# One stacked float32r product for the attention sinks, and the reciprocals taken a step earlier

## The chip, the cores and the metric

The kernel runs on one core of a Trainium2 chip. The metric is the device time of one execution in microseconds (us), as the median over several runs. The engines are named as in the profile: PE is the matrix engine (PEld its weight loads), DVE the vector engine, ACT the scalar engine, POOL the GpSimd engine, SP the engine whose queue issues most DMAs.

## What is computed

A sliding-window attention with four "sink" keys feeds two mixture-of-experts layers. The change touches the attention alone.

```
B, H, S, D = q.shape                       # 4, 8, 768, 64
scores = q @ k.T / sqrt(D)
keep = (key < n_sink) | (0 <= query - key < window)      # n_sink 4, window 128
a = exp(where(keep, scores, -1e9) - max)
a = a / (sum(a) + 1e-9)
x = (a @ v)                                # rows of 8 heads x 64 = 512
x = moe(x, w_gate, w1, w2)                 # top-1 of 8 experts, twice
x = moe2(x, modality, w_gate2, bias, w1, w2)
```

## The kernel before

**Tiling.** A block is 128 queries of one batch with all 8 heads; there are 6 blocks in each of 4 batches, 24 in all. A block's own keys and those of the block before it make the window; the 4 sink keys are held beside them. A block is done in 4 steps, one for each pair of heads, so the attention has 96 steps, and block g has the steps 4g to 4g+3. The text numbers the steps of a block 0 to 3 and lets the next block go on with 4, 5, 6.

**The pipeline of a step.** `scores` (PE) multiplies queries and keys into `s_ps` with a high and a low part of the keys; `highest` (DVE, L515) takes the negated maxima; `exps` (ACT, L425) writes `probs` and the row sums `sums`; `turn` (PE, L317) transposes `probs`; `out_T` copies the transposed pair to `probsT` (L230; ACT for the even steps, DVE for the odd ones); `weigh` (PE, L339) multiplies it with the values into `o_ps`. Step s on PE holds scores(s), weigh(s-2) and turn(s-1) in that order. Beside it, `round_parts` (ACT, L415 and L416) and `split_q` (DVE, L507, on partitions 64 to 127) and `split_k` (POOL, L610) prepare the high and low parts of queries and keys three or four steps ahead.

**The sinks.** Once the four pairs of a block have their exponentials, POOL gathers the 8 x 4 sink probabilities in `psink` (L604), PE transposes them (L325), ACT copies them to `sinkT` (L441), and PE multiplies `sinkT` with the sink rows of the values, `vsink`, a block-diagonal 32 x 512 matrix for each batch, into `o_ps` (L348). This plain float32 product stands behind weigh(3) and completes the block (`out_ready`). DVE then multiplies `o_ps` with the reciprocals `rsum` of the sums into `xrow` (`normalise`, L527, L529, L535, in step 5, behind highest(5)), and weigh(4), which overwrites `o_ps`, waits for that. The rest of the block's way is `turn_x`, `gate`, `choose` (DVE, L633 to L642, in step 4), `rank`, `seat` and an indirect DMA of POOL that scatters the rows to the experts' buckets.

**What sets the order.** Every engine has its own instruction stream, emitted by the same walk over the steps; semaphores alone tie the engines to each other. The first block and the end are written out, the steps of batches 1 to 3 are a loop. Late in the attention the first expert's weights are loaded into `staging` and split by ACT (L718), POOL and DVE (L724).

The lines that matter most:

```
            if k == PAIRS - 1:
                pe.wait_ge(sink_ready, b * NBLK + (g + 1))
...
            if s % 4 == 1 and has(b, s - 2):
                normalise((s - 2) // 4, b)
            if has(b, s + 3):
                split_q(s + 3, b)
            if has(b, s - 1):
                out_T(s - 1, b)
```

Of the kernel before, what the change touches and what calls it, by code (L numbers as in the profile page):

```python
# [18 lines left out]
ALU = mybir.AluOpType  # L19
ACT = mybir.ActivationFunctionType  # L20
AX = mybir.AxisListType
F32 = mybir.dt.float32
# [4 lines left out]
P = 128  # L27
# [85 lines left out]
def attention(nc, block, sb, ps, sem, cst, dram, stream, carry):  # L113
# [7 lines left out]
    values = sb("values", [P, NBLK, D], F32)  # L121
    vsink = sb("vsink", [H * NSINK, B, D], F32)
    probs = sb("probs", [P, 2, H, KEYS], F32)
    psink = sb("psink", [P, H, NSINK], F32)
    sums = sb("sums", [P, 2, H], F32)
# [3 lines left out]
    probsT = sb("probsT", [P, 2, 2, 2, P], F32)  # L129
    sinkT = sb("sinkT", [H * NSINK, P], F32)  # L130
    xrow = sb("xrow", [P, 2, ROW], F32)
# [22 lines left out]
    m_ps = ps("attn_misc", [P, 512], F32)  # L154
    sink_ps, logit_ps, rank_ps, total_ps = (m_ps[0:H * NSINK, 0:P], m_ps[:, 128:136], m_ps[:, 136:144],
                                            m_ps[:, 144:152])

    raw_loaded = [sem("raw_loaded_even"), sem("raw_loaded_odd")]
# [12 lines left out]
    pv_done = sem("pv_done")  # L171
    sink_turned = sem("sink_turned")
    sink_gathered = sem("sink_gathered")
    sink_ready = sem("sink_ready")
# [62 lines left out]
    def _(sp):  # L237
# [24 lines left out]
        for h in range(H):  # L262
            sp.dma_start(vsink[h * NSINK:(h + 1) * NSINK, :, h * DH:(h + 1) * DH],
                         dram["vsink"][h * NSINK:(h + 1) * NSINK]).then_inc(small_loaded, 16)
        for i in range(2, NBLK):
# [12 lines left out]
    def _(pe):  # L278
# [24 lines left out]
        def turn(j, b):  # L303
            i, k, g = of(j)
            pe.wait_ge(probs_ready, b * STEPS + (j + 1))
            bank = t_ps[(5 * g + [0, 1, 3, 4][k]) % 2]
            if k == 3:
                if has(b, 4 * g - 1):
                    pe.wait_ge(xT_ready, b * NBLK + g)
            elif k == 2:  # L310
                pair_out(4 * g + 1, b)
            elif has(b, 4 * g - 2 + k):
                pair_out(4 * g - 2 + k, b)
            for hh in range(2):
                for c in range(1 if i == 0 else 0, 2):
                    at = (2 * hh + c) * P
                    mm = pe.transpose(bank[:, at:at + P], probs[:, g % 2, 2 * k + hh, c * SIDE:c * SIDE + P], ident)  # L317
            mm.then_inc(turned, 1)
            if k == PAIRS - 1:
                if has(b, 4 * g - 1):  # L320
                    pe.wait_ge(sink_ready, b * NBLK + g)
                if has(b, 4 * g - 1):
                    pe.wait_ge(logits_out, b * NBLK + g)
                pe.wait_ge(sink_gathered, b * NBLK + (g + 1))
                pe.transpose(sink_ps, psink[:, :, :].rearrange("p h n -> p (h n)"), ident).then_inc(sink_turned, 1)  # L325

        def weigh(j, b):
# [16 lines left out]
            if k == PAIRS - 1:  # L344
                if isinstance(b, int) and b == 0:
                    pe.wait_ge(small_loaded, 16 * (4 + H))
                bb = b + g // NBLK
                pe.matmul(o_ps[:, :], sinkT[:, :], vsink[:, bass.ds(bb, 1), :].rearrange("p a n -> p (a n)"),  # L348
                          start=False, stop=True, skip_group_check=True).then_inc(out_ready, 1)
# [55 lines left out]
    def _(act):  # L405
# [24 lines left out]
        def out_T(j, b):  # L430
# [6 lines left out]
            if k == PAIRS - 1:  # L437
                act.wait_ge(sink_turned, b * NBLK + (g + 1))
                if has(b, 4 * g - 1):
                    act.wait_ge(out_ready, b * NBLK + g)  # L440
                nc.scalar.copy(sinkT[:, :], sink_ps).then_inc(sink_ready, 1)  # L441

        def step(s, b):
# [4 lines left out]
            if has(b, s + 4):  # L448
                round_parts(s + 4, b)
            if s % 4 == 2 and has(b, s - 3):  # L450
                g = (s - 3) // 4
# [25 lines left out]
    def _(dve):  # L477
# [3 lines left out]
        def prepare_gate():  # L481
# [3 lines left out]
            nc.vector.tensor_copy(before, cst("before")).then_inc(setup, 1)  # L485
            dve.wait_ge(small_loaded, 16 * (4 + H))
            nc.vector.tensor_copy(modalf[:, :], modal[:, :].rearrange("p (g w) -> p g w", w=2)[:, :, 0])\
# [30 lines left out]
        def out_T(j, b):  # L518
            if j % 2:
                dve.wait_ge(turned, b * STEPS + (j + 1))  # L520
                if has(b, j - 2):
                    dve.wait_ge(pv_done, b * STEPS + (j - 1))
                pair_copy(nc.vector.tensor_copy, j).then_inc(pT_dve, 1)

        def normalise(g, b):
            dve.wait_ge(probs_ready, b * STEPS + 4 * g + 4)
            nc.vector.tensor_scalar(denom[:, :], sums[:, g % 2, :], 1e-9, None, ALU.add).then_inc(norm_own, 1)  # L527
            dve.wait_ge(norm_own, b * 2 * NBLK + (2 * g + 1))
            nc.vector.reciprocal(rsum[:, :], denom[:, :]).then_inc(norm_own, 1)  # L529
            dve.wait_ge(norm_own, b * 2 * NBLK + (2 * g + 2))  # L530
            dve.wait_ge(out_ready, b * NBLK + (g + 1))
# [22 lines left out]
        def step(s, b):  # L554
# [6 lines left out]
            if has(b, s - 1):  # L561
                out_T(s - 1, b)
            if s == 4 and isinstance(b, int) and b == 0:
                prepare_gate()
# [22 lines left out]
    def _(pool):  # L587
        nc.gpsimd.memset(dram["zeros"], 0.0).then_inc(dram["zeros_ready"], 1)
        nc.gpsimd.memset(vsink[:, :, :], 0.0).then_inc(vsink_zero, 1)

# [7 lines left out]
        def gather_sinks(g, b):  # L598
# [4 lines left out]
            pool.sem_inc(pool_steps, 1)  # L603
            nc.gpsimd.tensor_copy(psink[:, :, :], probs[:, g % 2, :, P:SIDE]).then_inc(sink_gathered, 1)  # L604

# [789 lines left out]
```

## Time and profile before

| | |
|---|---|
| time, median of 3 runs | 1090.52 us (1090.51 to 1090.9) |
| the profiled execution | 1095.37 us, of which 1093.8 us lie between the first and the last instruction (the span) |
| busy share of the span | PE 94%, PEld 78%, DVE 48%, ACT 46%, POOL 24% |
| mean granted TensorE clock | 0.96 |
| attention | from the first scores at 12.72 us to the last sink product at 295.48 us |

The shares are means over stages with different limits. A timeline row gives the start, the duration, the engine, the line and the operation; a bracket at its end gives the idle time of the engine ahead of it and who ended it. A run of equal operations can be merged in one row (x8).

### The profile page before, as it was taken

To read this page: it belongs to the slowest core of one execution; us is meant where nothing else is said; L and a number is where in the kernel's file an instruction comes from. 1 tells how busy PE (TensorE), PEld (TensorE's weight loads), DVE (VectorE), ACT (ScalarE), POOL (GpSimd) and SP (SyncE) were. 2 spreads that over 40 slices of the span, in tenths; PEclk is the share of its full clock that TensorE was granted. 3 is DMA by queue.
4 is the path that set the end of the run, shared out by engine and by line. 5 is a ranking of instruction groups with operands and counts; after the bars stand their busy time and mean duration, and the time that the engine had idled before them with its cause. 6 is when DMAs were issued, how large, how long until landed. Compare 5 with 4: busy or idle time off the path is not lost. (4 is left out here: it accounts for less than half of the span.)

```text
span 1093.8 us, 23696 instructions
## 1 busy us (share of the span) xinstructions
PE 1025.9 (94%) x5796; PEld 851.0 (78%) x5797; DVE 519.7 (48%) x1510; ACT 497.9 (46%) x1258; POOL 264.0 (24%) x359
## 2 busy tenths in 40 slices
PE   7999999999759999999999999948999999999996
PEld 5887888878647888888887888737888888888884
DVE  4877767777746363265353663464311133111132
ACT  4777767777515443355352552414322243222242
POOL 3343433333630111113111111111211112111121
PEclk8999989999869999999999999979999999999998
DMA  6334333345139151153233551016511115111110
GB/s 222 128 132 164 128 139 143 117 168 191 59 119 334 44 190 40 40 182 123 102 116 112 187 186 40 30 45 251 187 43 46 42 53 176 49 39 49 39 39 3
DMA packets 45123, 122.88 MB, mean 112 GB/s; under 512 B 6060, under 2 KB 6940, under 8 KB 42016
## 3 DMA queue, kind: packets, MB, share of 16 engines
q1 hardware_dynamic: 36064, 99.44, 26.4%
q0 software_dynamic: 8880, 22.43, 5.8%
q10 hardware_dynamic: 144, 0.60, 0.1%
q8 instruction: 15, 0.25, 0.1%
q14 instruction: 20, 0.16, 0.0%
HBM read 98.86 MB, written 25.46 MB: 114 GB/s over the span
## 5 line engine op out<-in xcount | busy, mean ns | idle before, releaser
L866 PE MATMUL h_ps<-slots,xhi 128*128 (+1 forms) x440 | 181.1, 412 | 5.3 <-DVE xlo L1018 4.9
L866 PE MATMUL y_ps<-slots,hThi 128*128 x440 | 181.3, 412 | 3.9 <-DVE hTlo L1074 3.9
L868 PE MATMUL y_ps<-slots,hTlo 128*128 x440 | 174.9, 397 | 0.0
L867 PE MATMUL y_ps<-slots,hThi 128*128 x440 | 174.6, 397 | 0.0
L867 PE MATMUL h_ps<-slots,xhi 128*128 (+1 forms) x440 | 173.7, 395 | 0.0
L868 PE MATMUL h_ps<-slots,xlo 128*128 (+1 forms) x440 | 173.3, 394 | 0.0
L1074 DVE TENSOR_TENSOR hTlo<-hT_ps,hThi 128x512 fp32r<-128x512 f32 x110 | 70.9, 686 | 179.7 <-ACT hThi L997 179.5
L1018 DVE TENSOR_TENSOR xlo<-x_ps,xhi 128x512 fp32r<-128x512 f32 x57 | 39.4, 691 | 240.0 <-ACT xhi L972 238.7
L966 ACT ACTIVATE hid<-h_ps 128x512 f32<-128x512 f32 x110 | 65.9, 599 | 192.1 <-PE h_ps L868 192.1
L992 ACT ACTIVATE yrow<-y_ps,paybuf 128x512 f32<-128x512 f32 x55 | 37.9, 689 | 218.2 <-PE y_ps L868 218.2
L339 PE MATMUL attn_out<-values,probsT 128*128 128x64 f32 x704 | 100.3, 287 | 8.6 <-DVE probsT L230 5.1
L724 DVE TENSOR_TENSOR slots<-staging,slots 128x1024 f32 x88 | 105.0, 1255 | 6.4 <-ACT slots L718 3.9
L339 PEld LDWEIGHTS attn_out<-values,probsT 128*128 128x128 f32 x704 | 93.5, 204 | 15.8 <-DVE probsT L230 9.3
L610 POOL TENSOR_TENSOR k_lo<-raw,k_hi 128x264 fp32r<-128x264 f32 x96 | 73.6, 767 | 127.6 <-ACT k_hi L416 126.0
L866 PEld LDWEIGHTS h_ps<-slots,xhi 128*128 128x128 f32 x440 | 82.8, 188 | 22.6 <-issue 4.8
L866 PEld LDWEIGHTS y_ps<-slots,hThi 128*128 128x128 f32 x440 | 83.3, 189 | 20.6 <-issue 4.4
L868 PEld LDWEIGHTS y_ps<-slots,hTlo 128*128 128x128 f32 x440 | 83.1, 189 | 19.7
L868 PEld LDWEIGHTS h_ps<-slots,xlo 128*128 128x128 f32 x440 | 82.7, 188 | 20.0
L867 PEld LDWEIGHTS y_ps<-slots,hThi 128*128 128x128 f32 x440 | 83.2, 189 | 16.4
L867 PEld LDWEIGHTS h_ps<-slots,xhi 128*128 128x128 f32 x440 | 82.9, 188 | 15.9
L718 ACT CAST slots<-staging 128x1024 f32 (+1 forms) x96 | 94.4, 1057 | 0.3 <-DMA staging<-in_w 0.3
L1106 POOL DMA_INDIRECT bucket<-leaving,position x28 | 33.0, 1179 | 239.2 <-DVE yrow L1066 161.1
(173 smaller groups left out, 1721.0 us busy)
## 6 DMA issues: line engine op xcount, KB each, us to landing
staging<-in_w SPq DMA_DIRECT2D x48, 1024.0 KB, 6.7
raw<-in_qk SPq DMA_DIRECT2D x24, 1040.0 KB, 4.9
xin<-bucket SPq DMA_DIRECT2D x57, 256.0 KB, 2.7
values<-in_v SPq DMA_DIRECT2D x24, 256.0 KB, 5.0
bucket<-zeros POOLq DMA_DIRECT2D x10, 264.0 KB, 2.3
bucket<-zeros SPq DMA_DIRECT2D x6, 264.0 KB, 2.1
paybuf<-bucket POOLq DMA_DIRECT2D x55, 8.0 KB, 2.2
consts<-in_consts ACTq DMA_DIRECT2D x1, 584.0 KB, 7.0
```

The costliest lines, as they stand in the source:

```text
L339: mm = pe.matmul(o_ps[:, h * DH:(h + 1) * DH], probsT[:, j % 2, hh, c, :], values[:, key_block(i, c), h * DH:(h + 1) * DH], start=(h == 0 ...
L610: nc.gpsimd.tensor_tensor(keys_lo, keys, keys_hi.bitcast(F32), ALU.subtract).then_inc(k_split, 1)
L718: nc.scalar.copy(self.piece(slot, 0, k), self.staging[:, k, :]).then_inc(self.hi[k // 4], 1)
L724: tensor_tensor(self.piece(slot, 1, k), self.staging[:, k, :], self.piece(slot, 0, k).bitcast(F32), ALU.subtract).then_inc(self.lo[0 if k ...
L866: pe.matmul(out, lhs_hi[:, c, :], hi, start=(start and k == 0), stop=False, skip_group_check=True)
L867: pe.matmul(out, lhs_hi[:, c, :], lo, start=False, stop=False, skip_group_check=True)
L868: mm = pe.matmul(out, lhs_lo[:, c, :], hi, start=False, stop=(stop and k == len(chunks) - 1), skip_group_check=True)
L966: nc.scalar.activation(hid[:, half * 512:(half + 1) * 512], h_ps[:, half, :], ACT.Relu)\
L992: nc.scalar.activation(yrow[:, 0:D], y_ps[:, :], ACT.Copy, scale=paybuf[:, 1:2]).then_inc(y_kept, 1)
L1018: nc.vector.tensor_tensor(xlo[:, :, :].rearrange("p c n -> p (c n)"), x_ps[:, :], xhi[:, :, :].rearrange("p c n -> p (c n)").bitcast(F32), ...
L1074: nc.vector.tensor_tensor(hTlo[:, half * 4:half * 4 + 4, :].rearrange("p c n -> p (c n)"), hT_ps[:, half, :], hThi[:, half * 4:half * 4 + ...
L1106: pool.indirect_dma_start(out=target, out_offset=where, in_=rows[:, 0:width], in_offset=None, bounds_check=last_row, oob_is_err=False).the ...
```

## The change

The sink product becomes one float32r product over 96 rows. Its three groups of 32 rows hold: the rounded sink probabilities against the rounded sink values (low), the rest of the probabilities against the rounded values (mid), the rounded probabilities against the rest of the values (top). To that end POOL gathers the sinks three times over, ACT's copy rounds all 96 rows, and DVE overwrites the middle group with the difference. The sink values are loaded into a stretch of `staging` and split once, in step 2 of the first block: two copies on ACT, one subtraction on DVE. Besides, the two small operations that invert the sums move out of `normalise` into `invert_sums`, one step ahead.

```diff
-    vsink = sb("vsink", [H * NSINK, B, D], F32)
+    vsink = sb("vsink", [3 * H * NSINK, B, D], F32R)
-    psink = sb("psink", [P, H, NSINK], F32)
+    psink = sb("psink", [P, 3, H, NSINK], F32)
-    sinkT = sb("sinkT", [H * NSINK, P], F32)
+    sinkT = sb("sinkT", [3 * H * NSINK, P], F32R)
...
+    low, mid, top = (slice(i * H * NSINK, (i + 1) * H * NSINK) for i in range(3))
+    vsink_raw = stream.staging[low, 0:2, :].rearrange("p a (b n) -> p (a b) n", b=2)
...
-                pe.transpose(sink_ps, psink[:, :, :].rearrange("p h n -> p (h n)"), ident).then_inc(sink_turned, 1)
+                pe.transpose(sink_ps, psink[:, :, :, :].rearrange("p r h n -> p (r h n)"), ident)\
+                  .then_inc(sink_turned, 1)
...
                 if isinstance(b, int) and b == 0:
-                    pe.wait_ge(small_loaded, 16 * (4 + H))
+                    pe.wait_ge(vsink_split, 1)
...
-                nc.scalar.copy(sinkT[:, :], sink_ps).then_inc(sink_ready, 1)
+                nc.scalar.copy(sinkT[:, :], sink_ps).then_inc(sink_hi, 1)
...
+            if isinstance(b, int) and b == 0 and s == 2:
+                act.wait_ge(vsink_loaded, 16 * H)
+                for rows in (low, mid):
+                    last = nc.scalar.copy(vsink[rows, :, :], vsink_raw)
+                last.then_inc(vsink_hi, 1)
...
                 pair_copy(nc.vector.tensor_copy, j).then_inc(pT_dve, 1)
-
-        def normalise(g, b):
+            if j % 4 == PAIRS - 1:
+                g = j // 4
+                dve.wait_ge(sink_hi, b * NBLK + (g + 1))
+                nc.vector.tensor_tensor(sinkT[mid, :], sink_ps[mid], sinkT[mid, :].bitcast(F32), ALU.subtract)\
+                  .then_inc(sink_ready, 1)
+
+        def invert_sums(g, b):
             dve.wait_ge(probs_ready, b * STEPS + 4 * g + 4)
             nc.vector.tensor_scalar(denom[:, :], sums[:, g % 2, :], 1e-9, None, ALU.add).then_inc(norm_own, 1)
             dve.wait_ge(norm_own, b * 2 * NBLK + (2 * g + 1))
             nc.vector.reciprocal(rsum[:, :], denom[:, :]).then_inc(norm_own, 1)
+
+        def normalise(g, b):
...
+            if s % 4 == 0 and has(b, s - 1):
+                invert_sums((s - 1) // 4, b)
+            if s == 2 and isinstance(b, int) and b == 0:
+                dve.wait_ge(vsink_hi, 1)
+                nc.vector.tensor_tensor(vsink[top, :, :], vsink_raw, vsink[low, :, :].bitcast(F32), ALU.subtract)\
+                  .then_inc(vsink_split, 1)
...
-            nc.gpsimd.tensor_copy(psink[:, :, :], probs[:, g % 2, :, P:SIDE]).then_inc(sink_gathered, 1)
+            nc.gpsimd.tensor_copy(psink[:, :, :, :], probs[:, g % 2, :, P:SIDE].unsqueeze(1)
+                                  .broadcast_to([P, 3, H, NSINK])).then_inc(sink_gathered, 1)
```

DVE in steps 4 and 5 of a block, from the copy of the last pair (L230) to the multiplication into `xrow` (L535), before:

```order
L230 COPY probsT<-turned 128x512 [waits pv_done,turned]
L633 TENSOR_REDUCE gate_small<-attn_logits 128x1 [waits logits_out]
L635 TENSOR_SCALAR gate_small<-gate_small 128x1 [waits choice_own]
L637 SCALAR_TENSOR_TENSOR score<-attn_logits,gate_small,consts 128x8
L640 TENSOR_REDUCE gate_small<-score 128x1 [waits choice_own]
L642 TENSOR_SCALAR onehot<-score,gate_small 128x8 [waits choice_own]
L515 TENSOR_REDUCE nmax<-scores 128x2 [waits scores_ready]
L527 TENSOR_SCALAR denom<-sums 128x8 [waits probs_ready]
L529 RECIPROCAL rsum<-denom 128x8 [waits norm_own]
L535 TENSOR_TENSOR xrow<-attn_out,rsum 128x512 [waits out_ready,norm_own]
```

The same stretch of DVE with the change (L236 is the copy, L527 there is `highest`, L554 the multiplication):

```order
L236 COPY probsT<-turned 128x512 [waits pv_done,turned]
L539 TENSOR_TENSOR sinkT<-attn_misc,sinkT 32x128 [waits sink_hi]
L544 TENSOR_SCALAR denom<-sums 128x8 [waits probs_ready]
L546 RECIPROCAL rsum<-denom 128x8 [waits norm_own]
L659 TENSOR_REDUCE gate_small<-attn_logits 128x1 [waits logits_out]
L661 TENSOR_SCALAR gate_small<-gate_small 128x1 [waits choice_own]
L663 SCALAR_TENSOR_TENSOR score<-attn_logits,gate_small,consts 128x8
L666 TENSOR_REDUCE gate_small<-score 128x1 [waits choice_own]
L668 TENSOR_SCALAR onehot<-score,gate_small 128x8 [waits choice_own]
L527 TENSOR_REDUCE nmax<-scores 128x2 [waits scores_ready]
L554 TENSOR_TENSOR xrow<-attn_out,rsum 128x512 [waits out_ready,norm_own]
```

A subtraction is new behind the copy, and the two inverting operations now stand ahead of `choose` and not behind `highest`.

ACT in steps 2 and 3 of the first block, from the exponentials of step 2 to those of step 3, before:

```order
L425 ACTIVATE probs,sums<-scores,nmax 128x132 [waits max_ready]
L425 ACTIVATE probs,sums<-scores,nmax 128x132
L415 ACTIVATE q_parts<-raw 128x256
L416 CAST k_hi<-raw 128x2x132
L230 COPY probsT<-turned 128x2x128 [waits pv_done,turned]
L425 ACTIVATE probs,sums<-scores,nmax 128x132 [waits max_ready]
```

With the change:

```order
L432 ACTIVATE probs,sums<-scores,nmax 128x132 [waits max_ready]
L432 ACTIVATE probs,sums<-scores,nmax 128x132
L422 ACTIVATE q_parts<-raw 128x256
L423 CAST k_hi<-raw 128x2x132
L460 CAST vsink<-staging 32x2048 [waits vsink_loaded]
L460 CAST vsink<-staging 32x2048
L236 COPY probsT<-turned 128x2x128 [waits pv_done,turned]
L432 ACTIVATE probs,sums<-scores,nmax 128x132 [waits max_ready]
```

Two copies of 2048 elements stand ahead of the copy of pair 2. DVE in the same place, from the second `split_q` of the walk to the `split_q` behind highest(3), with the change (before, it is the same without L586):

```order
L519 SCALAR_TENSOR_TENSOR q_parts<-raw,q_parts 64x256 [waits q_rounded]
L527 TENSOR_REDUCE nmax<-scores 128x2 [waits scores_ready]
L519 SCALAR_TENSOR_TENSOR q_parts<-raw,q_parts 64x256 [waits q_rounded]
L236 COPY probsT<-turned 128x2x128 [waits turned]
L586 TENSOR_TENSOR vsink<-staging,vsink 32x2048 [waits vsink_hi]
L527 TENSOR_REDUCE nmax<-scores 128x2 [waits scores_ready]
L519 SCALAR_TENSOR_TENSOR q_parts<-raw,q_parts 64x256 [waits q_rounded]
```

Highest(3) now stands behind a subtraction that waits for both copies of ACT.

## Rows read from the trace of the kernel before

**Rows 1.** Busy time by engine in two stretches, with clock and DMA share.

```profile
core 0: us, PE busy (x) PEld busy (x) DVE busy (x) ACT busy (x) POOL busy (x), PEclk, DMA share, GB/s
100.00:150.00 50.00, 48.51 (x381) 42.63 (x380) 38.26 (x113) 35.50 (x134) 18.65 (x27) 0.97 0.39 136
104.00:108.00 4.00, 4.00 (x22) 3.47 (x21) 2.46 (x6) 2.53 (x10) 0.23 (x1) 0.57 0.66 266
```

**Rows 2.** Timeline of steps 4 and 5 of one block of the loop.

```profile
239.79 0.70 DVE L515 TENSOR_REDUCE nmax<-scores 128x2 f32<-128x520 f32 x1 [1.26 <-PE scores L295]
...
240.14 0.21 POOL L604 COPY psink<-probs 128x32 f32<-128x32 f32 x1
...
240.49 0.74 POOL L610 TENSOR_TENSOR k_lo<-raw,k_hi 128x264 fp32r<-128x264 f32 x1
240.52 0.99 DVE L507 SCALAR_TENSOR_TENSOR q_parts<-raw,q_parts 64x256 fp32r<-64x256 f32 x1
...
241.54 0.69 DVE L230 COPY probsT<-turned 128x512 f32<-128x512 f32 x1
...
242.29 1.10 PE L339 MATMUL attn_out<-values,probsT 128*128 128x64 f32 x8 [0.44 <-DVE probsT L230]
...
242.53 0.22 DVE L637 SCALAR_TENSOR_TENSOR score<-attn_logits,gate_small,consts 128x8 f32<-128x8 f32 x1
...
243.13 0.74 POOL L610 TENSOR_TENSOR k_lo<-raw,k_hi 128x264 fp32r<-128x264 f32 x1 [1.91 <-ACT k_hi L416]
...
243.32 1.12 PE L348 MATMUL attn_out<-vsink,sinkT 32*128 x2
243.73 0.17 DVE L527 TENSOR_SCALAR denom<-sums 128x8 f32<-128x8 f32 x1
...
244.38 0.66 PE L317 MATMUL turned<-consts,probs 128*128 128x128 f32 x4
244.48 0.69 DVE L535 TENSOR_TENSOR xrow<-attn_out,rsum 128x512 f32<-128x512 f32 x1 [0.34 <-PE attn_out L348]
...
245.72 0.55 PE L339 MATMUL attn_out<-values,probsT 128*128 128x64 f32 x3
```

**Rows 3.** Timeline of the expert stage, float32r products of 512 columns.

```profile
420.41 0.40 PE L866 MATMUL y_ps<-slots,hThi 128*128 x1
420.64 0.40 PE L867 MATMUL y_ps<-slots,hThi 128*128 x1
```

**Rows 4.** Timeline of step 4 of another block, DVE and POOL.

```profile
113.41 0.42 DVE L507 SCALAR_TENSOR_TENSOR q_parts<-raw,q_parts 64x256 fp32r<-64x256 f32 x1
113.44 0.99 POOL L610 TENSOR_TENSOR k_lo<-raw,k_hi 128x264 fp32r<-128x264 f32 x1 [0.19 <-ACT k_hi L416]
```

**Rows 5.** Timeline of the first block.

```profile
19.59 0.43 DVE L515 TENSOR_REDUCE nmax<-scores 128x2 f32<-128x264 f32 x1 [0.68 <-PE scores L295]
...
20.86 0.37 ACT L230 COPY probsT<-turned 128x256 f32<-128x256 f32 x1 [1.75 <-PE turned L317]
...
21.13 0.38 ACT L425 ACTIVATE probs<-scores,nmax 128x132 f32<-128x132 f32 x1
...
21.74 0.21 ACT L425 ACTIVATION_READ_ACCUMULATOR probs<-scores,nmax 128x1 f32 x1
...
22.63 0.39 PE L317 MATMUL turned<-consts,probs 128*128 128x128 f32 x2
...
27.62 0.69 DVE L535 TENSOR_TENSOR xrow<-attn_out,rsum 128x512 f32<-128x512 f32 x1
...
28.54 0.63 PE L339 MATMUL attn_out<-values,probsT 128*128 128x64 f32 x4 [1.26 <-DVE xrow L539]
```

**Rows 6.** Groups by line and shape, first 420 us: copies and subtractions of 1024 elements.

```profile
L724 DVE TENSOR_TENSOR slots<-staging,slots 128x1024 f32 x16 | 19.5, 1277 | 1.3 <-ACT slots L718 1.0 <-issue 0.4
...
L718 ACT CAST slots<-staging 128x1024 f32 x16 | 15.6, 1060 | 0.0
```

**Rows 7.** Timeline of DVE in the last blocks.

```profile
268.99 0.69 DVE L535 TENSOR_TENSOR xrow<-attn_out,rsum 128x512 f32<-128x512 f32 x1 [1.68 <-DMA bucket<-xrow,position]
...
291.76 7.83 DVE L637 SCALAR_TENSOR_TENSOR score<-attn_logits,gate_small,consts 128x8 f32<-128x8 f32 x1
```

More of the change, by code:

```diff
@@ L154, in attention @@
     m_ps = ps("attn_misc", [P, 512], F32)
-    sink_ps, logit_ps, rank_ps, total_ps = (m_ps[0:H * NSINK, 0:P], m_ps[:, 128:136], m_ps[:, 136:144],
+    sink_ps, logit_ps, rank_ps, total_ps = (m_ps[0:3 * H * NSINK, 0:P], m_ps[:, 128:136], m_ps[:, 136:144],
                                             m_ps[:, 144:152])
+    low, mid, top = (slice(i * H * NSINK, (i + 1) * H * NSINK) for i in range(3))
+    vsink_raw = stream.staging[low, 0:2, :].rearrange("p a (b n) -> p (a b) n", b=2)
     raw_loaded = [sem("raw_loaded_even"), sem("raw_loaded_odd")]
@@ L172, in attention @@
     sink_turned = sem("sink_turned")
+    sink_hi = sem("sink_hi")
+    vsink_loaded = sem("vsink_loaded")
+    vsink_hi = sem("vsink_hi")
+    vsink_split = sem("vsink_split")
     sink_gathered = sem("sink_gathered")
@@ L262, in _ @@
         for h in range(H):
-            sp.dma_start(vsink[h * NSINK:(h + 1) * NSINK, :, h * DH:(h + 1) * DH],
-                         dram["vsink"][h * NSINK:(h + 1) * NSINK]).then_inc(small_loaded, 16)
+            sp.dma_start(vsink_raw[h * NSINK:(h + 1) * NSINK, :, h * DH:(h + 1) * DH],
+                         dram["vsink"][h * NSINK:(h + 1) * NSINK]).then_inc(vsink_loaded, 16)
         for i in range(2, NBLK):
@@ L485, in prepare_gate @@
             nc.vector.tensor_copy(before, cst("before")).then_inc(setup, 1)
-            dve.wait_ge(small_loaded, 16 * (4 + H))
+            dve.wait_ge(small_loaded, 16 * 4)
             nc.vector.tensor_copy(modalf[:, :], modal[:, :].rearrange("p (g w) -> p g w", w=2)[:, :, 0])\
@@ L588, in _ @@
         nc.gpsimd.memset(dram["zeros"], 0.0).then_inc(dram["zeros_ready"], 1)
-        nc.gpsimd.memset(vsink[:, :, :], 0.0).then_inc(vsink_zero, 1)
+        nc.gpsimd.memset(vsink_raw, 0.0).then_inc(vsink_zero, 1)
         def scatter(g, b):
```

## The prediction, made before the result was known

> **What bounds the kernel now.** I read the busy shares by stretch first, then the timeline of a block, then the timeline of the start and of the end. The change touches the attention only, so the question is what ends last there. Over 50 us of the loop PE is busy for 48.51, DVE for 38.26 and ACT for 35.50 [rows 1]: PE is next to full, and nothing else is. But a busy PE is no proof, so the block's timeline decides [rows 2]. The reader should follow two handovers in it. First, weigh(3) starts at 242.29 after an idle 0.44, and DVE's copy of pair 3, which ends at 242.23, lets it go. That copy is late because split_q ahead of it took 0.99. Second, the sink product runs from 243.32 until turn(4) starts at 244.38, that is 1.06 us; DVE has its reciprocal ready at about 244.14, waits another 0.34 for the product, and multiplies at 244.48; weigh(4) follows at 245.72. So PE and DVE take turns in steps 4 and 5, and neither has much to spare. In the rest of the block PE leads: highest(4) waited 1.26 for the scores.
>
> **What the change does to a block, on PE.** The sink product falls from 1.06 us to one float32r pass. Such products of 512 columns start 0.23 us apart in the experts [rows 3]; with 96 rows there is none in this trace, so the bounds are 0.23 and 1.06, and I take 0.25, since it is the same type and the same number of columns. That takes 0.81 off PE. Against it, weigh(3) now waits for `sink_ready` from DVE's new subtraction, which stands behind the copy. For its length, a DVE operation on 8 elements takes 0.17 and one on 512 takes 0.69 [rows 2]; these are the bounds, and the line between them gives 0.29 for 128 elements. An operation on other partitions than the one ahead starts 0.03 after it ends (split_q at 240.52 after 240.49, the copy at 241.54 after 241.51). So weigh(3) starts 0.32 later, and what is queued behind it on PE (the sink product, turn(4), scores(6)) shifts with it. PE's own order thus brings weigh(4) forward by 0.81 - 0.32 = 0.49, to 245.23.
>
> **The same block on DVE.** The two inverting operations, 0.41 from denom's start at 243.73 to 244.14, only change place in the same stretch, so they cost and save nothing by the sum: they lie between the copy of pair 3 and the multiplication either way. What is left is the subtraction, 0.32. DVE was ready for the multiplication at 244.14, so it is ready at 244.46, about where it multiplies today (244.48). Weigh(4) follows the start of a multiplication by 0.92 where it waits for one (27.62 to 28.54 [rows 5]), so it starts at 245.38, 0.34 earlier than now. DVE would therefore end last, by a little. Between 0.34 and PE's 0.49 I take 0.4 us a block, the lower half of the span, since DVE's end is the later one. The move itself is worth nothing in this sum; with the shorter product it only keeps the 0.41 from standing directly ahead of a multiplication that no longer waits. From weigh(4) to the next highest(4) PE leads as before, and DVE waits there.
>
> The remaining edits of a block are hidden. POOL gathers 96 elements for 32: 0.21 now [rows 2], at most three times that, and PE turns the sinks only behind turn(3). ACT's copy has the same length in columns, and DVE reaches the subtraction well after it. The wider weight loads run beside other products.
>
> **How many blocks.** Of 24 I count 17 that gain, those of rows 2 and of rows 4 alike. The first is the start, below. The first blocks of batches 1 to 3 have shorter products on PE, so DVE is nearer to being late; for want of a row I give them nothing. The last three gain nothing either: there the multiplication waits 1.68 for the scatter DMA of two blocks earlier, and DVE's `choose` lies 7.83 us behind POOL's weight splits [rows 7]. 17 x 0.4 = 6.8 us.
>
> **What the change adds at the start.** ACT copies 2048 elements twice in step 2. A copy of 1024 takes 1.06 [rows 6], so one lies between 1.06 and 2.12; I take 2.0, near proportion. ACT stood idle for 1.75 ahead of 20.86 [rows 5], that is from 19.11; the copies fill 19.1 to 23.1. The loads that they wait for are small and were issued long before. DVE, which reached the place earlier, waits for both and then subtracts 2048 elements; 1024 take 1.28, so 1.28 to 2.55, and I take 2.3. It is done at 25.4. Highest(3), which started at 19.59, is queued behind it: 25.4 to 25.8. The exponentials of step 3 then take 0.82 (21.13 to 21.95), and turn(3) starts near 26.7 and not at 22.63: 4.1 us late. Nothing later takes this up, since the first weigh(4), at 28.54, waits 1.26 for DVE already and DVE's chain is the one that is late. The bounds are 0, if some slack of the start hides it, and the 5.8 by which highest(3) itself is late. I take 4.1.
>
> **The sum.** -6.8 + 4.1 = -2.7 us: the profiled execution, 1095.37, becomes 1092.7, and the median, which lies 4.85 lower at 1090.52, becomes 1087.8.
>
> **A lock between DVE and POOL.** In the block of rows 2, split_q starts 0.03 after POOL's split_k and takes 0.99, until shortly after that ends; in another block it starts 0.03 ahead of it and takes 0.42, and POOL's takes 0.99 [rows 4]. So whoever comes second stands still, and the order is settled by hundredths of a microsecond. This decides two rivals. The Trainium skill, in "SBUF — State Buffer", section "Who interferes with whom", says the same in general: a vector operation with two SBUF inputs and a GpSimd one that reads SBUF exclude each other, in order of issue. Both groups of rows agree with it. By that page the new subtraction, with one input in PSUM, is free of the lock, while the two-input operation of `choose` is not, which speaks against the change through the first rival.
>
> **Rival 1, slower: choose falls behind POOL.** L637 starts at 242.53 today, 0.60 ahead of POOL's next split_k at 243.13 [rows 2]. The subtraction and the moved operations push it back by 0.32 + 0.41 = 0.73 less what they overlap, to 243.2 or a little later, so it could find POOL running and stand until 243.87. It would end some 0.4 late, highest(5) and the multiplication with it, and weigh(4) would come near 245.8, 0.06 later than now. The point of decision is a shift of L637 by more than 0.60. In all 17 blocks this is +1.0, with the start +5.1: 1095.6. A late multiplication, however, gives ACT and POOL time and can turn the race of the next block, so half the blocks is likelier: 17 x 0.17 = 2.9 gained, 1091.7.
>
> **Rival 2, faster: split_q wins its race.** If POOL's longer gather or the new rhythm lets split_k come 0.05 later, split_q takes 0.42, the copy of pair 3 ends some 0.45 earlier, and the 0.44 of waiting goes. By the timelines about half of the 17 blocks now look like rows 2 and the others like rows 4. If 8 turn round this is another 3.6 us: 1084.2; with PE's 0.49 as well, 1082.7. Against it: `split_k` follows ACT's k_hi, which the change doesn't move.
>
> **Rival 3: the start is hidden**, through slack that I don't see: 1083.7. **Rival 4: the clock.** In 4 us the mean granted clock was 0.57 [rows 1], so it was at its lower level for about 3.4 of them, right after a sink product; that costs at most half, 1.7 us. PE will idle for 0.75 ahead of weigh(3) in place of 0.44, but the low-row product is gone; two falls more or fewer are 3 us either way: 1084.5 or 1091.
>
> **Chances.** The forecast 0.40, rival 1 0.27, rival 2 0.20, rival 3 0.05, rival 4 0.08. A measurement of this kernel tells 0.2% from no change, 2.2 us: faster is below 1088.3, slower above 1092.7. The forecast's own range is 1086 to 1090 (0.34 to 0.49 a block, 3.5 to 5 at the start), a little over half of it faster, the rest the same. Rival 1 is same or slower, even chances. Rivals 2 and 3 are faster, rival 4 is spread. Faster 0.48, same 0.31, slower 0.21. The range runs from 1081 (rival 2 and some luck with the clock) to 1095 (most of rival 1).
>
> **What would show it.** Sink product to turn(4): 0.25 us, or the first term is wrong. The subtraction 0.29 long, weigh(3) 0.3 later behind the copy. Steady blocks 0.4 us shorter. Weigh(4) waiting briefly for the multiplication. L637 at 0.22 us, or rival 1 has come; split_q at 0.99 in about half of the blocks, or rival 2 has. Turn(3) of the first block near 26.7. The forecast is wrong above all if either race turns in most blocks, or if the first weigh(4) comes less than 3 us late.

## The result, and the profile after

The changed kernel takes 1081.46 us as the median of 5 runs (1079.78 to 1083.84), against 1090.52 for the kernel before (5 runs, 1089.1 to 1091.63): a ratio of 0.9919, 95% interval 0.9901 to 0.9938. The profiled execution after took 1083.08 us, with a span of 1081.5 and a mean clock of 0.968. The forecast was 1087.8. Its sign held; it was 6.3 us short. The time lies at the lower end of the stated range of 1081 to 1095, and below the forecast's own 1086 to 1090.

The windows of the loop after answer to [rows 1] (columns as there).

```profile
100.00:150.00 50.00, 47.20 (x407) 43.50 (x404) 40.64 (x123) 37.95 (x141) 22.06 (x29) 1.00 0.41 143
104.00:108.00 4.00, 3.56 (x30) 3.29 (x31) 3.73 (x13) 2.91 (x12) 0.79 (x1) 1.00 0.75 262
```

PE is busy for 47.2 of 50 us and not 48.5, with more instructions done (407 for 381), and DVE for 40.6 and not 38.3. DVE has come closer to being the bound. The clock in the second window is 1.00, where it was 0.57.

The timeline after of steps 4 and 5 of a block of the loop answers to [rows 2].

```profile
123.14 0.70 DVE L527 TENSOR_REDUCE nmax<-scores 128x2 f32<-128x520 f32 x1 [1.23 <-PE scores L301]
...
123.88 0.42 DVE L519 SCALAR_TENSOR_TENSOR q_parts<-raw,q_parts 64x256 fp32r<-64x256 f32 x1
123.92 0.98 POOL L636 TENSOR_TENSOR k_lo<-raw,k_hi 128x264 fp32r<-128x264 f32 x1
...
125.15 0.28 DVE L539 TENSOR_TENSOR sinkT<-attn_misc,sinkT 32x128 fp32r<-32x128 f32 x1
...
125.58 1.08 PE L346 MATMUL attn_out<-values,probsT 128*128 128x64 f32 x8 [0.38 <-DVE sinkT L539]
...
126.45 0.23 DVE L668 TENSOR_SCALAR onehot<-score,gate_small 128x8 bf16<-128x8 f32 x1
126.46 0.48 PE L355 MATMUL attn_out<-vsink,sinkT 96*128 x1
126.50 0.79 POOL L636 TENSOR_TENSOR k_lo<-raw,k_hi 128x264 fp32r<-128x264 f32 x1 [1.59 <-ACT k_hi L423]
...
126.78 0.60 PE L323 MATMUL turned<-consts,probs 128*128 128x128 f32 x4
...
127.33 0.68 DVE L554 TENSOR_TENSOR xrow<-attn_out,rsum 128x512 f32<-128x512 f32 x1
...
128.24 0.52 PE L346 MATMUL attn_out<-values,probsT 128*128 128x64 f32 x3
```

The reader should see three things. From sink product to turn(4) it is now 0.32 us (126.46 to 126.78). Weigh(3) waits 0.38 for the new subtraction.
In other blocks that second race goes the other way. The timeline of such a block, and of the `split_q` behind highest(2) that comes after it:

```profile
169.30 0.83 DVE L668 TENSOR_SCALAR onehot<-score,gate_small 128x8 bf16<-128x8 f32 x1
...
169.35 0.75 POOL L636 TENSOR_TENSOR k_lo<-raw,k_hi 128x264 fp32r<-128x264 f32 x1 [1.59 <-ACT k_hi L423]
...
172.70 0.75 POOL L636 TENSOR_TENSOR k_lo<-raw,k_hi 128x264 fp32r<-128x264 f32 x1 [2.60 <-ACT k_hi L423]
172.75 0.99 DVE L519 SCALAR_TENSOR_TENSOR q_parts<-raw,q_parts 64x256 fp32r<-64x256 f32 x1
```

`onehot` is recorded from 169.30 to 170.13, that is until POOL is done at 170.10: 0.83 for 0.23. Its recorded start is 0.05 ahead of POOL's here too; the difference is a matter of thousandths. Over the loop it takes 0.23 wherever it starts 0.049 or more ahead, and 0.72 to 0.83 in the nine blocks where it starts 0.048 or less ahead, or later than POOL. The multiplication comes 0.6 later, and then `split_q` meets POOL as well and stands for 0.99.

The start after, which answers to [rows 5]:

```profile
18.84 3.81 ACT L460 CAST vsink<-staging 32x2048 fp32r<-32x2048 f32 x2
...
22.68 2.28 DVE L586 TENSOR_TENSOR vsink<-staging,vsink 32x2048 fp32r<-32x2048 f32 x1 [3.93 <-ACT vsink L460]
...
25.00 0.43 DVE L527 TENSOR_REDUCE nmax<-scores 128x2 f32<-128x264 f32 x1
...
26.33 0.69 PE L323 MATMUL turned<-consts,probs 128*128 128x128 f32 x2 [2.12 <-ACT probs L432]
...
29.06 0.77 PE L355 MATMUL attn_out<-vsink,sinkT 96*128 96x512 f32 x1
...
31.89 1.07 PE L346 MATMUL attn_out<-values,probsT 128*128 128x64 f32 x8 [0.62 <-DVE xrow L558]
```

And DVE in the last block, with the two weight splits of POOL beside it, which answers to the second of [rows 7]:

```profile
283.22 4.64 POOL L750 TENSOR_TENSOR slots<-staging,slots 128x1024 fp32r<-128x1024 f32 x2
...
284.45 3.44 DVE L544 TENSOR_SCALAR denom<-sums 128x8 f32<-128x8 f32 x1
```

**Where the time went.** Compared by the starts of the same instructions in the two profiled executions:

| | before | after | gained since the row above |
|---|---|---|---|
| first sink product | 24.86 | 29.06 | -4.20 |
| last sink product but one | 280.97 | 272.30 | 12.87 |
| first product of the experts | 320.40 | 309.19 | 2.54 |
| last product of PE | 1084.28 | 1072.00 | 1.07 |

In the second row lie four blocks of before at a lowered clock, 12.42, 12.80, 12.43 and 12.50 us from sink product to sink product, beside 11.58, 9.65, 11.58 and 11.58 at the same places without: 0.84 + 3.15 + 0.85 + 0.92 = 5.76. After has none (the mean clock from 30 to 255 us is 1.00). What is left of the row, 7.1, is the blocks themselves. The sum is 12.28; the medians differ by 9.06, since the execution of before lay 4.85 above its median and that of after 1.62.

### The profile page after: what moved, and what is told of

Same layout as the page of the kernel before. It is cut to its first block and busy times, and to the rows that moved or that the text cites. A ratio compares the mean times of both kernels' runs of the same rounds, so it can differ in the third digit from the quotient of the medians.

```text
span 1081.5 us, 23681 instructions
## 1 busy us (share of the span) xinstructions
PE 999.1 (92%) x5772; PEld 837.5 (77%) x5773; DVE 523.5 (48%) x1535; ACT 503.3 (47%) x1260; POOL 273.4 (25%) x359
## 5 line engine op out<-in xcount | busy, mean ns | idle before, releaser
L346 PE MATMUL attn_out<-values,probsT 128*128 128x64 f32 x704 | 97.2, 280 | 20.4 <-DVE xrow L558 9.0
L346 PEld LDWEIGHTS attn_out<-values,probsT 128*128 128x128 f32 x704 | 89.1, 196 | 30.7 <-DVE probsT L236 13.9
L636 POOL TENSOR_TENSOR k_lo<-raw,k_hi 128x264 fp32r<-128x264 f32 x96 | 77.4, 807 | 101.9 <-ACT k_hi L423 100.2
```

The lines of the kernel that those rows point to most:

```text
L346: mm = pe.matmul(o_ps[:, h * DH:(h + 1) * DH], probsT[:, j % 2, hh, c, :], values[:, key_block(i, c), h * DH:(h + 1) * DH], start=(h == 0 ...
L636: nc.gpsimd.tensor_tensor(keys_lo, keys, keys_hi.bitcast(F32), ALU.subtract).then_inc(k_split, 1)
```

## The experiments

Ratios are against the kernel before, timed on the same chip beside each of them. The medians of the kernel before in the four groups are 1090.4 to 1091.6 us, so medians of different groups can be compared to about 1 us. "Block" is the time from one sink product to the next; an ordinary block is any but the first two of a batch, and "second blocks" are those of batches 1 to 3, from the first block's sink product to the second's.

**1. The product without the move.** The inverting operations go back into `normalise`.

```diff
         def normalise(g, b):
+            invert_sums(g, b)
...
-            if s % 4 == 0 and has(b, s - 1):
-                invert_sums((s - 1) // 4, b)
```

> The changed kernel with the two inverting operations back in step 5, behind highest(5). Theory A (the shorter product pays, the move only matters through the lock with POOL's split_k): choose is pushed back by the subtraction alone, so its last operation (onehot) stays at 0.23 us in every block; denom now falls behind split_k instead and takes about 0.6, the multiplication starts near 1.2 us behind the sink product in all blocks, blocks near 11.0 us, time 1079 to 1085. Rival B (the move is what pays): back to 1087 or more.

Measured: 1087.3 us (12 runs), ratio 0.9954 [0.9929, 0.9978]. The `split_q` behind highest(4) takes 0.42 in every ordinary block here too, so it is not the move that turns this race. Ordinary blocks are 10.83 to 10.95, even, with `onehot` at 0.23; the second blocks take 11.49 to 11.59. The profiled execution had two blocks at a lowered clock (12.38 and 10.23 beside 9.54, 3.5 us together), and its first expert product came 4.4 later than in the changed kernel; without the two blocks it would be within 1 us. The move thus gains in the median, 5.9 us, which is rival B, but this profile puts most of that on the clock. The other executions say the same: the five of the twelve with a mean clock of 0.967 or more took 1082.3 to 1084.2 us, as theory A had it, and the seven at 0.962 or less 1087.2 to 1090.0. The changed kernel's five have 0.965 to 0.968 and took 1079.8 to 1083.8. At a like clock the move is thus worth little, 1.7 us by the medians of these five and those five; why the clock falls more often without it stays open.

**2. The move without the product.** `invert_sums` as in the change, in the kernel before.

> The kernel before with nothing but the two inverting operations moved one step ahead. Theory A: the multiplication still waits for the long product, so 1089 to 1092, and split_q keeps taking 0.99 in about half of the blocks. Rival B: 1082 to 1086.

Measured: 1091.99 (12 runs), ratio 1.0008 [0.9989, 1.0027]. Most blocks are 11.58, `split_q` stands for 0.98 to 1.00 in the same place of the step as before (in twelve blocks, for nine before), and the multiplication waits for the product. `onehot` stands here too, for 0.60 to 0.71 in fourteen blocks, and with the long product this costs nothing. Alone, the move is worth nothing, as the forecast had it.

**3. The longer gather alone.**

```diff
-            nc.gpsimd.tensor_copy(psink[:, :, :], probs[:, g % 2, :, P:SIDE]).then_inc(sink_gathered, 1)
+            nc.gpsimd.tensor_copy(psink[:, :, :, :], probs[:, g % 2, :, P:SIDE].unsqueeze(1)
+                                  .broadcast_to([P, 3, H, NSINK])).then_inc(sink_gathered, 1)
```

> The kernel before with POOL gathering the sinks three times over (96 elements, 0.27 us for 0.21); the product uses the first copy alone and is as before. If the longer gather is what makes split_q win its race with split_k, split_q takes 0.42 in most blocks and the time falls by 2 to 4 us, to 1086.5 to 1088.5. If it is the rhythm of the new block, split_q stays at 0.99 in about half of the blocks and the time is 1090.5 within 1.5.

Measured: 1092.58 (10 runs), ratio 1.0022 [1.0, 1.0044], 0.6 above the upper end of what was expected. A block of its timeline:

```profile
123.18 0.26 POOL L604 COPY psink<-probs 128x96 f32<-128x96 f32 x1
...
123.53 0.74 POOL L611 TENSOR_TENSOR k_lo<-raw,k_hi 128x264 fp32r<-128x264 f32 x1
123.56 1.00 DVE L507 SCALAR_TENSOR_TENSOR q_parts<-raw,q_parts 64x256 fp32r<-64x256 f32 x1
```

The gather of 0.26 for 0.21 does not turn the race. With runs 1 and 2, what turns it is the edit of the product as a whole; that it does so through the rhythm of PE and DVE is argued, not tried by itself.

**4. The inverting operations behind `choose`.** In the changed kernel `invert_sums` is emitted behind `choose` in step 4, so `onehot` comes 0.27 earlier.

> The changed kernel with the two inverting operations behind choose and not ahead of it, still in step 4. Theory A: choose ends ahead of split_k in every block (onehot at 0.23 and never 0.83), all steady blocks take 10.6 us, some ten blocks gain up to 1.0: 1071 to 1075. Rival C (PE or the start sets the end, the lock costs nothing): 1080 to 1083.

Measured: 1082.62 (6 runs), ratio 0.9916 [0.9889, 0.9942], no different from the changed kernel: the total is rival C's and not theory A's. In its timeline the race is won by 0.33:

```profile
126.18 0.23 DVE L668 TENSOR_SCALAR onehot<-score,gate_small 128x8 bf16<-128x8 f32 x1
...
126.51 0.75 POOL L636 TENSOR_TENSOR k_lo<-raw,k_hi 128x264 fp32r<-128x264 f32 x1 [1.59 <-ACT k_hi L423]
```

All ordinary blocks are 10.61 to 10.75, and the last sink product but one comes at 268.98, 3.3 earlier. So in the six ordinary blocks in which `onehot` had stood, the lock cost what it seemed to cost, 0.9 to 1.0 us each. Theory A's "every block" did not come: in the second blocks `onehot` stands for 0.64 and `split_q` for 0.98, and these take 11.91 to 11.93, for 11.48 to 11.49 in the changed kernel. Of the 3.3, 2.4 are left at the first expert product and 1.65 at 701 us, and in the two profiled executions these go in one place. The windows of the same 5 us in this kernel and in the changed one:

```profile
700.00:705.00 5.00, 5.00 (x21) 4.10 (x20) 4.89 (x6) 1.49 (x3) 1.36 (x2) 0.66 0.03 5
```

```profile
700.00:705.00 5.00, 3.99 (x21) 3.46 (x22) 5.00 (x7) 3.14 (x4) 1.41 (x2) 1.00 0.02 2
```

Behind the same idle 2.39 of PE its clock falls here (0.66) and not there. At 708.6 the lead is gone.

**5. The sink values split batch by batch.** In step 2 only the 512 columns of the first batch are split; the others follow in later steps of that batch (the semaphore waits for the pieces are left out here).

```diff
-            if isinstance(b, int) and b == 0 and s == 2:
+            if isinstance(b, int) and b == 0 and s in (2, 8, 12, 16):
                 act.wait_ge(vsink_loaded, 16 * H)
+                one = slice(max(0, s // 4 - 1), max(1, s // 4))
                 for rows in (low, mid):
-                    last = nc.scalar.copy(vsink[rows, :, :], vsink_raw)
+                    last = nc.scalar.copy(vsink[rows, one, :], vsink_raw[:, one, :])
...
-            if s == 2 and isinstance(b, int) and b == 0:
+            if isinstance(b, int) and b == 0 and s in (2, 11, 15, 19):
```

> The changed kernel, but only the first batch's 512 columns of the sink values are split in step 2 of the first block; those of the other three batches follow in later steps of the first batch, one batch in each of three blocks. Theory (the start costs 4.2 us because two copies of 1.9 us on ACT and the subtraction of 2.28 on DVE stand ahead of the third step's maxima, and nothing later takes it up): the copies fall to about 0.55 each and the subtraction to 0.69, which fits nearly into the 1.75 us that ACT stood idle there; turn(3) of the first block comes near 23.2 and not at 26.33, its sink product near 25.6 and not at 29.06, and the kernel gains 2.5 to 3.5 us on the changed one: 1078 to 1079.5. Rival (something later absorbs the start, so it costs nothing in the end): within 1 us of the changed kernel's 1081.5.

Measured: 1082.48 (7 runs), ratio 0.9915 [0.9883, 0.9947]. The first sink product comes at 24.36, 4.7 earlier, but the second is only 2.7 and the third 0.4 ahead of the changed kernel. The rival holds, to 1.0 us: the lead is lost within two blocks, and the last sink product but one comes at 274.25, 1.95 later than in the changed kernel. One row of the loss is a piece that meets POOL, 1.18 us for 0.68:

```profile
46.93 1.18 DVE L590 TENSOR_TENSOR vsink<-staging,vsink 32x512 fp32r<-32x512 f32 x1
```

**6. Runs 4 and 5 together.**

> The run before and the inverting operations behind choose in one kernel. Theory: what the start gives (about 3 us at the last sink product) adds to what the free choose gives there (3.3 us), so that the last sink product comes some 6 us earlier than in the changed kernel; of the total I expect less, because the first of the two gains was given back behind the attention when it was tried alone: 1076 to 1079. Rival (the time behind the attention is set by something that does not move with it): no faster than the run before, and the same total as the changed kernel, 1081.5.

Measured: 1080.77 (6 runs), ratio 0.9888 [0.9856, 0.992], which cannot be told from either. The last sink product but one comes at 269.74, no earlier than in run 4. The two leads don't add.

**7. No subtraction on DVE.** The wait of weigh(3) hangs on ACT's copy alone.

```diff
-                nc.scalar.copy(sinkT[:, :], sink_ps).then_inc(sink_hi, 1)
+                nc.scalar.copy(sinkT[:, :], sink_ps).then_inc(sink_ready, 1)
...
-            if j % 4 == PAIRS - 1:
-                g = j // 4
-                dve.wait_ge(sink_hi, b * NBLK + (g + 1))
-                nc.vector.tensor_tensor(sinkT[mid, :], sink_ps[mid], sinkT[mid, :].bitcast(F32), ALU.subtract)\
-                  .then_inc(sink_ready, 1)
```

> The changed kernel without DVE's new subtraction; ACT's copy alone lets weigh(3) go, so the middle group of rows holds the rounded probabilities a second time and the sink term of the output is about doubled. It tells what the third of the edit that DVE pays costs. Theory (DVE ends last in steps 4 and 5, and the subtraction of 0.28 stands on its chain in every block): weigh(3) starts about 0.3 earlier behind the copy, choose comes 0.3 earlier and is ahead of POOL's split of the keys again, the blocks are all near 10.3 to 10.6 us, and the attention's last sink product comes 5 to 8 us earlier; the total 1076 to 1080. Rival (PE alone sets the block, the subtraction fits into DVE's idle time): blocks as in the changed kernel, within 1.5 us of 1081.5.

Measured: 1085.87 (9 runs), ratio 0.9942 [0.9921, 0.9964], 4.4 above the changed kernel. But its attention is much shorter: ordinary blocks of 10.19 to 10.30 (second ones 11.46 to 11.47), 229.9 us from the first sink product to the last but one for 243.2, the first expert product at 296.79 for 309.19. From there to PE's last product it takes 777.7 us, for 762.8. The doubled sinks change what goes into the gate, so the experts have other work; that this is the reason was not tried by itself. Only the attention can be read here. It says that 0.28 of DVE is worth 0.4 in a free block and 1.3 to 1.4 in an ordinary one where `onehot` stood.

**8. The split on POOL.** The same sums, but POOL splits the sinks ahead of the turn, and DVE's subtraction is gone as in run 7 (that part of the edit is left out here).

```diff
-    low, mid, top = (slice(i * H * NSINK, (i + 1) * H * NSINK) for i in range(3))
+    low, top, mid = (slice(i * H * NSINK, (i + 1) * H * NSINK) for i in range(3))
...
+            nc.gpsimd.tensor_copy(psink[:, 0:2, :, :], sinks.unsqueeze(1).broadcast_to([P, 2, H, NSINK]))\
+              .then_inc(sink_hi, 1)
+            pool.wait_ge(sink_hi, b * NBLK + (g + 1))
+            nc.gpsimd.tensor_tensor(psink[:, 2, :, :], sinks, psink[:, 0, :, :].bitcast(F32), ALU.subtract)\
+              .then_inc(sink_gathered, 1)
```

> The changed kernel with the sinks split ahead of the turn: POOL writes the rounded probabilities twice (64 elements) and the rest once (a subtraction of 32 elements), PE turns all three, ACT's copy lets weigh(3) go, and DVE subtracts nothing; the product is the same. Run before last, with no subtraction at all, the last sink product came at 272.62 and not at 286.27, and the first expert product at 296.79 and not at 309.19, but the doubled sinks changed the routing, so its total told nothing. Theory (the 0.28 on DVE's chain is what pushes choose behind POOL and makes weigh(3) wait): blocks near 10.2 us, the last sink product near 273, the first expert product near 298, and since the experts' part is then that of the changed kernel, a total of 1069 to 1072. Rival (the second POOL operation only moves the wait: PE turns the sinks 0.2 later behind turn(3), weigh(3) waits for ACT's copy instead): blocks as in the changed kernel, a total of 1079 to 1083.

("Run before last" there is run 7.)

Measured: 1068.01 (5 runs, 1067.24 to 1070.66), ratio 0.9778 [0.9751, 0.9804]. This version beats both kernels. Its timeline in the place of the one above:

```profile
118.59 0.24 POOL L625 CAST psink<-probs 128x64 fp32r<-128x64 f32 x1
...
118.91 0.25 POOL L628 TENSOR_TENSOR psink<-probs,psink 128x32 fp32r<-128x32 f32 x1
118.94 0.51 DVE L519 SCALAR_TENSOR_TENSOR q_parts<-raw,q_parts 64x256 fp32r<-64x256 f32 x1
119.12 0.93 POOL L635 TENSOR_TENSOR k_lo<-raw,k_hi 128x264 fp32r<-128x264 f32 x1
...
121.15 0.48 PE L355 MATMUL attn_out<-vsink,sinkT 96*128 x1
...
121.20 0.23 DVE L667 TENSOR_SCALAR onehot<-score,gate_small 128x8 bf16<-128x8 f32 x1
...
121.56 0.74 POOL L635 TENSOR_TENSOR k_lo<-raw,k_hi 128x264 fp32r<-128x264 f32 x1 [1.51 <-ACT k_hi L423]
```

POOL's second operation pushes `split_k` to 0.18 behind `split_q`, and `onehot` is 0.36 ahead of the next one. Ordinary blocks are 10.19 to 10.39, second ones 10.54 to 10.56, and after 47 us no `split_q` stands for more than 0.52. From the first sink product to the last but one it is 226.3 us, for 243.2 in the changed kernel. Run 7, with no subtraction on any engine, had 229.9, so by run 7 13.3 of the 16.9 come from taking it off DVE. The other 3.6 come with POOL's second operation, most of them in the second blocks: there `onehot` and `split_q` still stand in run 7, and not here.

**9. Run 8 with the values split batch by batch.**

> The run before, and the sink values split batch by batch, as in the run of that name. Theory (with choose no longer behind POOL, the pieces of batches 1 to 3 fit into idle time of ACT and DVE, and what the start loses stays won): the first sink product near 24.4 and not at 29, and 2 to 4 us less than the run before in all. Rival (the pieces cost in the first batch what the start gives, as they did before): within 1 us of the run before.

Measured: 1067.33 (5 runs, 1063.46 to 1068.39), ratio 0.9774 [0.9747, 0.9801], the same as run 8. The first sink product leads by 4.7, and 1.7 of that is left at the 22nd; in these two executions the lead then grows again (3.3 at the last but one), but the median shows 0.7. The rival holds.

**10. Run 8 without the move.** The edit of run 1 in the kernel of run 8.

> The split on POOL, but with the two inverting operations back behind highest(5), directly ahead of the multiplication, as in the kernel before: only the first half of the change, without the move. Theory (with a short product, DVE's chain from the copy of pair 3 to the multiplication ends last, and 0.41 directly ahead of it delays weigh(4) by 0.2 to 0.4 a block): blocks 10.4 to 10.6 us and not 10.2, a total 3 to 7 us above the 1068 of the split on POOL, most of it in the attention. Rival (weigh(4) has slack behind turn(4) and scores(6), so the two operations fit): within 1.5 us of 1068.

Measured: 1078.11 (4 runs), ratio 0.9882 [0.9861, 0.9903], 10.1 us above run 8, more than the theory had. The reason stands in its timeline:

```profile
114.73 0.74 POOL L634 TENSOR_TENSOR k_lo<-raw,k_hi 128x264 fp32r<-128x264 f32 x1 [1.53 <-ACT k_hi L423]
...
115.00 0.50 DVE L539 TENSOR_SCALAR denom<-sums 128x8 f32<-128x8 f32 x1
...
115.94 0.69 DVE L550 TENSOR_TENSOR xrow<-attn_out,rsum 128x512 f32<-128x512 f32 x1 [0.21 <-DVE rsum L541]
...
116.86 1.08 PE L346 MATMUL attn_out<-values,probsT 128*128 128x64 f32 x8 [0.86 <-DVE xrow L554]
```

Behind highest(5) the small addition to the sums falls into POOL's `split_k` and takes 0.50 for 0.17, so weigh(4) waits 0.86. Seven blocks have such a stand (0.50 to 0.67), and the interval behind each is 11.2 to 11.4 us, for 10.2 to 10.4 in run 8. They make 6.7 of the 10.6 us by which the attention is longer up to the last sink product but one; the second blocks, 11.26 to 11.30, make another 2.2.

## Why the prediction came out as it did

**The product.** Forecast 0.25 from sink product to turn(4), measured 0.32 in the block that answers to [rows 2]: 0.74 gained for 0.81. The step was right.

**The subtraction.** Forecast 0.29, measured 0.28; weigh(3) waits 0.28 to 0.46 behind it, 0.36 to 0.38 in most blocks. Its length was right, its price was not: with its place on DVE's chain and the race behind it, taking it off DVE made the attention 13.3 us shorter (run 7), and with it on POOL the kernel is 13 us faster (run 8).

**The block.** Forecast 0.4 in each of 17, all alike. Over the first 21 intervals, place by place and with the four falls of the clock taken out as above, five in which no `split_q` stands before or after gain 0.50 to 0.53 (11.15 to 10.62, or 9.65 to 9.13 at the start of a batch). Six gain 0.87 to 0.97: there a `split_q` stood before and none stands after. Nine are 11.5 to 11.6 and gain nothing; three of these, 11.15 before, lose 0.36 to 0.40. In each of these nine a `split_q` stands for 0.97 to 0.99, the one behind highest(2). Before, too, nine stood between 60 and 270 us, those behind highest(4). So rival 2 came everywhere by its own sign (the `split_q` of step 4 is at 0.42 to 0.51 in the loop), and the lock was not gone; it had moved. The prediction called itself wrong above all if a race turned in most blocks: this one turned in all nine in which it had been lost, and another was lost in nine. In six of the nine blocks `onehot` had stood for 0.77 to 0.83 ahead of the `split_q`, and run 4 shows that freeing it frees these six. That is rival 1 with its price (nothing gained) and with another instruction: I looked at the operation L637, with two inputs in SBUF, and not at `onehot`, two instructions later and nearer to POOL's start. The other three are the second blocks; what makes them late is not shown.

The blocks sum to 7.1 for 6.8, and that is luck: 5.5 of the six, 2.6 of the five, 0.2 of the first, less 1.0 in the nine and 0.2 in the 22nd. Nor is a free block as forecast. Of its 0.53, the rows shown explain 0.36 (0.74 of the product less 0.38 of weigh(3)'s wait); the rest was not traced. And weigh(4) waits for the multiplication only in the nine blocks and in the short interval at the start of each later batch (0.29 to 0.43), not in a free block, so there DVE's chain does not end last.

The Trainium skill, "SBUF — State Buffer", section "Who interferes with whom", counts `tensor_scalar` among the operations that can, under conditions on their operands, take the port pair shared with GpSimd, and lets the order of issue decide who stands. The rows agree: `onehot` and the addition to the sums, both of that kind and 8 elements long, take 0.23 and 0.17 ahead of POOL, and 0.83 and 0.50 behind it.

**The start.** Forecast 4.1, measured 4.20. The copies took 1.9 each (forecast 2.0), the subtraction 2.28 (2.3), and turn(3) came at 26.33 (26.7). That nothing later takes it up held only in part: the first weigh(4) came at 31.89 for 28.54, 3.35 late, but the second sink product was 4.0 late again. In runs 5 and 9, most of the time won at the start was lost again in the next blocks; whether to the pieces that were put there or to a slack that the prediction did not see stays open.

**The end of the attention.** "The last three gain nothing" was wrong: 2.54. [Rows 7] show L637 standing for 7.83 behind POOL's weight splits. After, the moved addition stands there, for 3.44, until two of those splits are done. I had the row and did not ask what would stand in that place. The runs give it about 0.9 of the 2.54: where an operation of `choose` stands there again (runs 4 and 6, for 5.6 us), the stretch from the last sink product but one to the first expert product is 37.8 and 38.0 us, for 36.9 in the changed kernel. The rest comes with the short product: with the long one the stretch is 38.9 to 39.4 in all three profiles, run 2 with the moved addition among them. How the product does this was not traced.

**The clock.** The forecast itself took the clock as unchanged; rival 4 priced two falls at 3 us and got 0.08. In the executions shown, the four falls of before are 5.76 in the loop (each of the three short ones costs 0.84 to 0.92, not the 1.7 that rival 4 had as its most), and the last 1.07 come with a fall at 710 to 715 us (0.70 before). Less the 3.23 by which the two executions differ in their distance from their medians, that is 3.6. So the 6.3 are 0.2 for blocks and start, 2.5 for the end, and a remainder of 3.6, the largest part. The other executions of before put some 2 of it on the clock: over the 60 timed beside the experiments the median is 1091.0, over the 18 of them with a mean clock of 0.967 or more it is 1089.1, and over the eight at 0.959 or less 1095.8. The remaining 1.6 is what the profiled execution after lies above its median, at no lower clock than the others; it stays open.

The cause of the falls stays open too. Between the second and the 22nd sink product three profiles with the long product (before, runs 2 and 3) show nine, and nine profiles with the short one two, both in run 1. The mean clocks of all executions go the same way: below 0.965 in 14 of the 22 of runs 2 and 3 and in seven of the 12 of run 1, and in none of the 47 of the changed kernel and runs 4 to 10. The nine begin 1.2 to 2.2 us behind the start of a sink product, the two of run 1 1.8 and 6.1 behind. In the four of before PE was idle for no more than 0.02 between the product and the fall, but in three of them for 0.43 to 0.45 shortly ahead of the product. That the product makes the falls was not tried by itself, and run 1 shows that they also come without the long one.

## What to carry to other kernels

When work is added to an engine that shares a port with another, list every instruction behind it up to the next one that somebody waits for, and its distance from the other engine's starts: a lock of some tenths moves from one instruction to the next, and counting it at one place misses it. Put a small operation on the engine with idle time ahead of the handover: here 0.25 on POOL in place of 0.28 on DVE was worth 13 us, partly because `split_k`, POOL's next operation, then started later. And a move that is worth nothing alone (run 2) can be worth 10 us (run 10) once its neighbour has become short.

## What the runs showed of the hardware that was not expected

An operation on 8 elements can stand as long as a large one: 0.50 to 0.83 us for 0.17 to 0.23, and 3.44 behind two splits of 2.3 us. Whether it stands can hang on thousandths of a microsecond: in the changed kernel `onehot` never stood when it started 0.049 or more ahead of POOL, and always when it started 0.048 or less ahead. A float32r product of 96 rows and 512 columns lets the next product start 0.32 us later, where the plain float32 one of 32 rows took 1.06. The clock fell to its lower level in a stream in which PE stood idle for no more than 0.45 us at a time in the 3 us ahead of each of the four falls in the loop, and it stayed low while PE was busy for 4.00 of 4.00 us [rows 1]; behind the same idle 2.39 us it fell in one kernel and not in another (run 4).
